# Where GpSimd computes the low half of a gated tile within a slot of the second layer: ahead of the slot's pieces of weights, or behind them

## The chip, the core and the metric

One core of a Trainium2 chip runs the whole program. The metric is the device time of one execution in microseconds. TensorE is called PE here, VectorE DVE, ScalarE ACT, GpSimd POOL and SyncE SP, as in the profile.

## What is computed

```python
state = zeros((B, H, D, D))                                  # B, H, S, D = 4, 8, 768, 48
for t in range(S):
    kt, vt, rt = k[:, :, t], v[:, :, t], r[:, :, t]
    y[:, :, t] = einsum('bhd,bhde->bhe', rt, state + einsum('bhd,bhe->bhde', u * kt, vt))
    state = w[:, :, None] * state + einsum('bhd,bhe->bhde', kt, vt)
x = y as (3072, 384)
p = domain_probs / (domain_probs.sum(-1) + 1e-9)             # 4 experts
x = sum(p[:, e] * (relu(x @ w1[e]) @ w2[e]) for e in range(4))   # first layer, 1024 wide each
h = x @ w_in                                                 # second layer, 2048 wide
out = (h * cos(h)) @ w_out
```

All is float32. To keep that precision on PE, every factor of a product is split into a high half (the value rounded to the matmul's format) and a low half (the rest), and three products are added: high by high, high by low, low by high.

## The kernel before

The 768 steps are cut into 6 chunks of 128; with 4 batches a chunk is 512 columns. Each chunk passes the attention part, the first layer (a stage of kind M, 32 tiles of 128 hidden features) and the second layer (a stage of kind G, 16 tiles). The stages run in the order M0, M1, G0, M2, G1, M3, G2, M4, G3, M5, G4, G5. All tiles in this order are numbered t, k is a tile's number within its stage, and four tiles make a unit that shares one load of weights. "Slot t" is what an engine does in the pass of its loop for tile t. The five engines run their own programs and meet only through semaphores.

In slot t PE does `up(t)` (L1044 to L1076, matmuls on L1074): 9 matmuls, 3 blocks of 128 inputs by 3 products, into a PSUM bank. Then it does `down(t - 3)` (L1078 to L1104, matmuls on L1100), 9 matmuls that add the tile of three slots ago into the output's banks. Before the first tile of a unit `up` waits for all three pieces of that unit's low up weights (`up_rdy`); `down` of a gated tile waits for its low half (`g_lo`). M stages also carry the attention part of a later chunk, in bursts of small matmuls.

For a gated tile ACT copies the product scaled to turns (`turns`, L648), DVE takes the whole turns away (`angle`, L877, L881, L888), ACT takes the cosine (`cosine`, L654, L656), DVE multiplies (`gate`, L871), ACT rounds to the high half `h_hi` (`gated_high`, L661), and POOL subtracts it to give the low half `h_lo` (`gated_low`, L504). The cosine and what follows for tile t are done in slot t+1.

Weights come from memory by SP as raw pieces, a third of a unit each. For each piece ACT makes the high half (`up_high` L616, `dn_high` L623) and POOL the low half (`up_low` L477, `dn_low` L483). In the four slots of a unit n these are, for `up_low`, piece 0, 1 and 2 of unit n+1 in slots 0, 1 and 2, and for `dn_low`, pieces 1 and 2 of unit n in slots 0 and 1 and piece 0 of unit n+1 in slot 3. ACT's order in a gated slot is `turns(t)`, `cosine(t-1)`, its pieces of weights, `gated_high(t-1)`.

Two more things run beside a G stage. In slot k=3 after an M stage DVE weighs the last expert's sums (L859), and POOL adds them to `xacc` in three pieces (`add_expert`, L493). In slots k=5, 7 and 9 of G0 to G3 ACT and DVE split a later chunk's input (`split_x`, L606 and L819), and in G4 in k=6, 8 and 10 that of G5 (`split_x2`).

Of the kernel before, what the change touches and what calls it, by code (L numbers as in the profile page):

```python
# [50 lines left out]
TILE = []  # L51
# [68 lines left out]
def loads_n(P):  # L120

    return 16 * (P if P >= 2 else 1)


def build(nc, k_t, r_t, k_n, v_n, wu, dp, w_up, w_dn, masks, ident, out, p_rows):
    ctx = ExitStack()
    with ctx:
# [83 lines left out]
        def kN(P, gi):  # L211
            return (kN1 if P == 1 else kN0)[gi]
# [25 lines left out]
        def x_of(kind, c):  # L238
            if kind == "M":
                return x0 if c == 0 else x1  # L240
            return x0 if c < NC - 1 else x1
# [83 lines left out]
        def cols(i):  # L325
            return slice(i * WCOLS // PW, (i + 1) * WCOLS // PW)
# [139 lines left out]
        @block.gpsimd  # L466
        def _(pool):
            def scale_kn(P, gi):
                q = 2 * (P % 2) + gi
                pool.wait_ge((kn1_in if P == 1 else kn_in)[gi], 16 if P == 1 else loads_n(P))  # L470
                rows = kN(P, gi)[:, :, 0:PR]
                nc.gpsimd.tensor_tensor(rows, rows, pw_nat[:, q, :].unsqueeze(1).broadcast_to([128, B, PR]),
                                        ALU.mult).then_inc(kst, 1)

            def up_low(n, i):
                pool.wait_ge(up_hi, PW * n + i + 1)
                nc.gpsimd.tensor_tensor(w_split[:, n % 2, UP_LO, cols(i)], wu_raw[:, cols(i)],  # L477
                                        w_split[:, n % 2, UP_HI, cols(i)].bitcast(F32),
                                        ALU.subtract).then_inc(up_rdy, 1)

            def dn_low(n, i):
                pool.wait_ge(dn_hi, PW * n + i + 1)
                nc.gpsimd.tensor_tensor(w_split[:, n % 2, DN_LO, cols(i)], wd_raw[:, cols(i)],  # L483
                                        w_split[:, n % 2, DN_HI, cols(i)].bitcast(F32),
                                        ALU.subtract).then_inc(dn_rdy, 1)

            def add_expert(ce):
                c, e = divmod(ce, E)
                for m in range(KT):
                    pool.wait_ge(ev_m, KT * ce + m + 1)  # L490
                    if e > 1:
                        pool.wait_ge(padd, 9 * c + KT * (e - 2) + m + 1)
                    nc.gpsimd.tensor_tensor(xacc[:, m, :], xacc[:, m, :], stage[:, m, :], ALU.add).then_inc(padd, 1)  # L493

            def x2_low(c, m):
                pool.wait_ge(x2_hi_done, KT * c + m + 1)
                hi, lo = x_of("G", c)
                nc.gpsimd.tensor_tensor(lo[:, m, :], xacc[:, m, :], hi[:, m, :].bitcast(F32),
                                        ALU.subtract).then_inc(x2_ready, 1)

            def gated_low(t):
                g = G_NO[t]
                pool.wait_ge(g_hi, g + 1)
                nc.gpsimd.tensor_tensor(h_lo[t % HB][:, :], ang[t % HB][:, :], h_hi[t % HB][:, :].bitcast(F32),  # L504
                                        ALU.subtract).then_inc(g_lo, 1)

            nc.gpsimd.memset(half0[:, :, :], 0.0).then_inc(cleared, 1)
            nc.gpsimd.memset(half1[:, :, :], 0.0).then_inc(cleared, 1)
            nc.gpsimd.memset(a_sb0[:, :, :], 0.0).then_inc(cleared, 1)
            nc.gpsimd.memset(a_sb1[:, :, :], 0.0).then_inc(cleared, 1)  # L510
            nc.gpsimd.memset(state[:, :, :, :], 0.0).then_inc(cleared, 1)
            nc.gpsimd.memset(pw_dn[:, :, C - 1:C], 1.0).then_inc(pw_chain, 1)
            pool.wait_ge(squares, 8)
            for i in range(7):
                n = 1 << i
                by = w_sq[:, i, :].unsqueeze(2).broadcast_to([128, Q, n])
                pool.wait_ge(pw_chain, i + 1)
                nc.gpsimd.tensor_tensor(pw_dn[:, :, C - 2 * n:C - n], pw_dn[:, :, C - n:C], by,
                                        ALU.mult).then_inc(pw_chain, 1)
            for i in range(PW):  # L520
                up_low(0, i)
            pool.wait_ge(nat_done, 1)
            for P in range(2):
                for gi in range(2):
                    scale_kn(P, gi)
            dn_low(0, 0)

            for t in range(TILES):
                kind, c, k, before = TILE[t]
                n, k4 = divmod(t, FT)  # L530
                if t and TILE[t - 1][0] == "G":
                    gated_low(t - 1)
                if kind == "M":
                    if k in (11, 19, 27) and k > 11:
                        add_expert(E * c + k // 8 - 1)
                    if 1 <= c <= NC - 1 and k in ((6, 7, 8) if c == 1 else (1, 2, 3)):
                        x2_low(c - 1, k - (6 if c == 1 else 1))
                    if c + 1 < NC - 1 and k % 16 in (4, 6):
                        scale_kn(2 * (c + 1) + k // 16, (k % 16 - 4) // 2)
                if k == 3 and t > 3 and TILE[t - 4][0] == "M":  # L540
                    add_expert(E * TILE[t - 4][1] + E - 1)
                if k4 < PW and n + 1 < NU:
                    up_low(n + 1, k4)
                if k4 == 3 and n + 1 < NU:
                    dn_low(n + 1, 0)
                if k4 < 2:
                    dn_low(n, k4 + 1)
            gated_low(TILES - 1)

        @block.scalar  # L550
# [397 lines left out]
        def _(pe):  # L948
# [77 lines left out]
            def burst(t, P, i):  # L1026
                _, c, k, _ = TILE[t]
                if i == 0 and k == 1 and c >= 2:
                    pe.wait_ge(bank_free, FIRST["M", c])
                if i == 0:  # L1030
                    pe.wait_ge(y_done, 2 * P)
                    pe.wait_ge(st_new, 4 * P if P // 2 < NC - 1 else 4 * min(P, PAIRS - 2))
                    if P // 2 == NC - 1 and P % 2:
                        pe.wait_ge(m_act, ma_n(P - 1, 6))
                if i <= 6:
                    level(P, i)
                elif i <= 9:
                    values(P, i - 8)
                else:
                    if P == 1:  # L1040
                        state_sums(0)
                    state_sums(P)
# [155 lines left out]
```

## Time and profile before

| | |
|---|---|
| median of 3 runs | 1445.77 us (1444.57 to 1447.59) |
| the profiled execution's own time | 1445.82 us |
| its span on the core | 1444.0 us |
| PE busy | 1384.9 us, 96% of the span |
| POOL busy | 815.1 us, 56% |
| DVE busy | 763.3 us, 53% |
| ACT busy | 732.2 us, 51% |
| mean granted clock of PE | 0.984 |

The span is what the trace covers; the time of a run has a little more around it. Busy shares are means over stages with different limits. A matmul's end is modelled in the trace, so the idle time of PE in a view is counted from a modelled end; the distance between two starts is the surer measure. A granted clock of 1.00 is PE's higher level, 2.4 GHz, and a stretch at half of it runs at 1.2 GHz.

### The profile page before, as it was taken

How to read it: one execution, taken by the hardware profiler on the slowest of the kernel's cores; microseconds unless marked ns; L12 is line 12 of the kernel's file. 1: busy time of each engine (PE TensorE's matmuls, PEld its weight loads, DVE VectorE, ACT ScalarE, POOL GpSimd, SP SyncE). 2: the span in 40 equal slices, each digit the busy share in tenths (PEclk: the TensorE clock that was granted, in tenths of full speed). 3: DMA queues.
4: the chain of work that ended last, by engine and by line, in shares of the span. 5: the costliest groups of instructions: out<-in, count | busy, mean ns of one | idle time of the engine just before them, and what ended most of it. 6: DMA issues, size and time to landing. Idle time of an engine off the chain costs nothing.

```text
span 1444.0 us, 24006 instructions
## 1 busy us (share of the span) xinstructions
PE 1384.9 (96%) x9104; PEld 1119.4 (78%) x9104; DVE 763.3 (53%) x1090; ACT 732.2 (51%) x1269; POOL 815.1 (56%) x634
## 2 busy tenths in 40 slices
PE   7599999999989999998999999999999899998998
PEld 5488888888867788886788887778888788887786
DVE  9462736454377727356834437762625632226765
ACT  3443444535367534456643537753446653336786
POOL 5133545454477535467744547844546774557785
PEclk9799999999999999999999999999999999999999
DMA  5335333343423353333334242333332343332231
GB/s 181 117 93 158 89 110 118 101 141 91 144 81 88 103 159 89 101 113 103 91 120 135 83 141 83 88 110 114 88 92 82 87 138 102 103 95 81 80 117 37
DMA packets 84161, 153.33 MB, mean 106 GB/s; under 512 B 11216, under 2 KB 11344, under 8 KB 84048
## 3 DMA queue, kind: packets, MB, share of 16 engines
q1 hardware_dynamic: 83904, 151.80, 35.3%
q8 instruction: 73, 1.20, 0.4%
q14 instruction: 40, 0.33, 0.1%
q10 hardware_dynamic: 144, 0.01, 0.0%
HBM read 142.28 MB, written 4.77 MB: 102 GB/s over the span
## 4 chain that ended last, share of the span: by engine, by line
PE 78%; POOL 9%; DVE 5%; ACT 4%; issue 3%; DMA 0%; SPq 0%; POOLq 0%; ACTq 0%; DVEq 0%
PE ps L1074 36%; PE ps L1100 32%; PE ps L987 4%; POOL h_lo L504 3%; POOL w_split L477 3%; POOL w_split L483 2%; PE ps L983 2%; PE ps L1006 1%; POOL xacc L493 1%; PE ps L1010 1%; DVE turn L877 1%; DVE kA L738 1%; ACT h_hi L661 1%; PE ps L974 1%; ACT turn L648 1%
## 5 line engine op out<-in xcount | busy, mean ns | idle before, releaser
L1074 PE MATMUL ps<-x_hi,w_split 128*128 128x512 f32 x1728 | 598.9, 401 | 30.6 <-POOL w_split L477 21.2
L1100 PE MATMUL ps<-h_hi,w_split 128*128 128x512 f32 x1728 | 581.1, 391 | 2.6 <-POOL h_lo L504 1.5
L477 POOL TENSOR_TENSOR w_split<-wu_raw,w_split 128x512 fp32r<-128x512 f32 x216 | 289.6, 1341 | 369.4 <-ACT w_split L616 369.4
L1074 PEld LDWEIGHTS ps<-x_hi,w_split 128*128 128x128 f32 x1728 | 327.3, 189 | 116.0 <-POOL w_split L477 29.3
L1100 PEld LDWEIGHTS ps<-h_hi,w_split 128*128 128x128 f32 x1728 | 325.5, 188 | 75.5 <-issue 6.3
L483 POOL TENSOR_TENSOR w_split<-wd_raw,w_split 128x512 fp32r<-128x512 f32 x216 | 288.3, 1335 | 115.5 <-ACT w_split L623 115.5
L1074 PE MATMUL ps<-x_lo,w_split 128*128 128x512 f32 x864 | 340.3, 394 | 0.0
L641 ACT ACTIVATE h_hi<-ps 128x512 fp32r<-128x512 f32 x192 | 114.8, 598 | 442.9 <-PE ps L1074 442.6
L1100 PE MATMUL ps<-h_lo,w_split 128*128 128x512 f32 x864 | 336.9, 390 | 0.0
L864 DVE SCALAR_TENSOR_TENSOR h_lo<-ps,h_hi 128x512 fp32r<-128x512 f32 x192 | 133.3, 694 | 382.2 <-ACT h_hi L641 382.1
L1100 PEld LDWEIGHTS ps<-h_lo,w_split 128*128 128x128 f32 x864 | 162.6, 188 | 33.4
L504 POOL TENSOR_TENSOR h_lo<-ang,h_hi 128x512 fp32r<-128x512 f32 x96 | 126.6, 1319 | 107.6 <-ACT h_hi L661 107.3
L1074 PEld LDWEIGHTS ps<-x_lo,w_split 128*128 128x128 f32 x864 | 163.9, 190 | 30.2
L877 DVE TENSOR_SCALAR turn<-turn 128x512 f32<-128x512 f32 x96 | 85.4, 889 | 125.4 <-ACT turn L648 125.4
L616 ACT ACTIVATE w_split<-wu_raw 128x512 fp32r<-128x512 f32 x216 | 134.1, 621 | 0.2
L623 ACT ACTIVATE w_split<-wd_raw 128x512 fp32r<-128x512 f32 x216 | 134.1, 621 | 0.0
L751 DVE TENSOR_SCALAR K<-K,w_sq 128x256 f32<-128x256 f32 x144 | 98.9, 712 | 56.1 <-PE ps L987 43.3
L562 ACT ACTIVATE R<-R,w_sq 128x512 f32<-128x512 f32 x84 | 61.8, 737 | 98.9 <-PE ps L987 66.3
L648 ACT ACTIVATE turn<-ps 128x512 f32<-128x512 f32 x96 | 57.2, 596 | 83.6 <-PE ps L1074 82.2
L661 ACT ACTIVATE h_hi<-ang 128x512 fp32r<-128x512 f32 x96 | 60.2, 627 | 52.9 <-DVE ang L871 52.8
L987 PEld LDWEIGHTS ps<-R,K 128*64 128x64 f32 x1920 | 63.6, 141 | 25.7 <-issue 20.4
L987 PE MATMUL ps<-R,K 128*64 128x64 f32 x1920 | 72.3, 229 | 6.3 <-DVE K L751 4.1
(67 smaller groups left out, 1109.4 us busy)
## 6 DMA issues: line engine op xcount, KB each, us to landing
wu_raw<-w_up SPq DMA_DIRECT2D x216, 256.0 KB, 2.7
wd_raw<-w_dn SPq DMA_DIRECT2D x216, 256.0 KB, 2.8
K<-k_t SPq DMA_DIRECT2D x24, 256.0 KB, 3.5
vN<-v_n SPq DMA_DIRECT2D x24, 256.0 KB, 4.6
p_bc<-p_rows SPq DMA_DIRECT2D x24, 256.0 KB, 3.5
kN<-k_n SPq DMA_DIRECT2D x20, 256.0 KB, 5.5
R<-r_t SPq DMA_DIRECT2D x48, 96.0 KB, 2.3
out<-stage SPq DMA_DIRECT2D x5, 768.0 KB, 4.4
```

What stands on the lines that cost most here:

```text
L477: nc.gpsimd.tensor_tensor(w_split[:, n % 2, UP_LO, cols(i)], wu_raw[:, cols(i)], w_split[:, n % 2, UP_HI, cols(i)].bitcast(F32), ALU.subtr ...
L483: nc.gpsimd.tensor_tensor(w_split[:, n % 2, DN_LO, cols(i)], wd_raw[:, cols(i)], w_split[:, n % 2, DN_HI, cols(i)].bitcast(F32), ALU.subtr ...
L504: nc.gpsimd.tensor_tensor(h_lo[t % HB][:, :], ang[t % HB][:, :], h_hi[t % HB][:, :].bitcast(F32), ALU.subtract).then_inc(g_lo, 1)
L616: nc.scalar.activation(w_split[:, n % 2, UP_HI, cols(i)], wu_raw[:, cols(i)], ACT.Copy).then_inc(up_hi, 1)
L623: nc.scalar.activation(w_split[:, n % 2, DN_HI, cols(i)], wd_raw[:, cols(i)], ACT.Copy).then_inc(dn_hi, 1)
L641: nc.scalar.activation(h_hi[t % HB][:, :], ps[:, up_bank(t), :], ACT.Relu).then_inc(relu_done, 1)
L751: nc.vector.tensor_scalar(v, v, w_sq[:, i, q:q + 1], None, ALU.mult).then_inc(k_upd, 1)
L864: nc.vector.scalar_tensor_tensor(h_lo[t % HB][:, :], ps[:, up_bank(t), :], 0.0, h_hi[t % HB][:, :].bitcast(F32), ALU.max, ALU.subtract).th ...
L877: nc.vector.tensor_scalar(n, n, -ROUND, None, ALU.add).then_inc(g_int, 1)
L987: last = nc.tensor.matmul(ps[rows, at_bank, col:col + HC], K[q][:, a, rows], moving[:, :, :, 1, :], start=True, stop=True)
L1074: last = nc.tensor.matmul(ps[:, up_bank(t), :], w, x[:, i, :], start=i == 0 and j == 0, stop=i == KT - 1 and j == 2)
L1100: last = nc.tensor.matmul(ps[:, 2 + m, :], w, h[t % HB][:, :], start=first and j == 0, stop=final and j == 2)
```

## The change

In POOL's loop over the tiles `gated_low(t - 1)` stood at the front of slot t. Now it stands at the back of the slot wherever tile t is gated too, behind the slot's `add_expert`, `up_low` and `dn_low`. In the first slot of an M stage that follows a G stage it stays at the front.

```diff
--- before
+++ after
@@ -528,9 +528,9 @@
             for t in range(TILES):
                 kind, c, k, before = TILE[t]
                 n, k4 = divmod(t, FT)
-                if t and TILE[t - 1][0] == "G":
-                    gated_low(t - 1)
                 if kind == "M":
+                    if k == 0 and before == "G":
+                        gated_low(t - 1)
                     if k in (11, 19, 27) and k > 11:
                         add_expert(E * c + k // 8 - 1)
                     if 1 <= c <= NC - 1 and k in ((6, 7, 8) if c == 1 else (1, 2, 3)):
@@ -545,6 +545,8 @@
                     dn_low(n + 1, 0)
                 if k4 < 2:
                     dn_low(n, k4 + 1)
+                if kind == "G" and TILE[t - 1][0] == "G":
+                    gated_low(t - 1)
             gated_low(TILES - 1)
```

POOL in stage G0, from the low half of tile k=2 to the piece of weights that PE needs for its slot k=8. `h_lo` has four buffers, 56 to 59 for k=0 to 3 and again; L477 and L483 are pieces of weights, L493 is `add_expert`. Before:

```order
L504 TENSOR_TENSOR h_lo_58<-ang_62,h_hi_54 128x512
L493 TENSOR_TENSOR xacc<-xacc,stage 128x512 x3
L483 TENSOR_TENSOR w_split<-wd_raw,w_split 128x512
L504 TENSOR_TENSOR h_lo_59<-ang_63,h_hi_55 128x512
L477 TENSOR_TENSOR w_split<-wu_raw,w_split 128x512
L483 TENSOR_TENSOR w_split<-wd_raw,w_split 128x512
L504 TENSOR_TENSOR h_lo_56<-ang_60,h_hi_52 128x512
L477 TENSOR_TENSOR w_split<-wu_raw,w_split 128x512
L483 TENSOR_TENSOR w_split<-wd_raw,w_split 128x512
L504 TENSOR_TENSOR h_lo_57<-ang_61,h_hi_53 128x512
L477 TENSOR_TENSOR w_split<-wu_raw,w_split 128x512
```

The same place now:

```order
L493 TENSOR_TENSOR xacc<-xacc,stage 128x512 x3
L483 TENSOR_TENSOR w_split<-wd_raw,w_split 128x512
L504 TENSOR_TENSOR h_lo_58<-ang_62,h_hi_54 128x512
L477 TENSOR_TENSOR w_split<-wu_raw,w_split 128x512
L483 TENSOR_TENSOR w_split<-wd_raw,w_split 128x512
L504 TENSOR_TENSOR h_lo_59<-ang_63,h_hi_55 128x512
L477 TENSOR_TENSOR w_split<-wu_raw,w_split 128x512
L483 TENSOR_TENSOR w_split<-wd_raw,w_split 128x512
L504 TENSOR_TENSOR h_lo_56<-ang_60,h_hi_52 128x512
L477 TENSOR_TENSOR w_split<-wu_raw,w_split 128x512
L504 TENSOR_TENSOR h_lo_57<-ang_61,h_hi_53 128x512
```

Each low half has moved behind the two or four pieces of its slot; ahead of the last L477 stands one low half less.

POOL in slots k=9 and k=10 of G0, up to the last piece of weights for PE's slot k=12. Before:

```order
L504 TENSOR_TENSOR h_lo_56<-ang_60,h_hi_52 128x512
L477 TENSOR_TENSOR w_split<-wu_raw,w_split 128x512
L483 TENSOR_TENSOR w_split<-wd_raw,w_split 128x512
L504 TENSOR_TENSOR h_lo_57<-ang_61,h_hi_53 128x512
L477 TENSOR_TENSOR w_split<-wu_raw,w_split 128x512
```

The same place now:

```order
L477 TENSOR_TENSOR w_split<-wu_raw,w_split 128x512
L483 TENSOR_TENSOR w_split<-wd_raw,w_split 128x512
L504 TENSOR_TENSOR h_lo_56<-ang_60,h_hi_52 128x512
L477 TENSOR_TENSOR w_split<-wu_raw,w_split 128x512
L504 TENSOR_TENSOR h_lo_57<-ang_61,h_hi_53 128x512
```

The last L477 now stands ahead of the low half of tile k=9 instead of behind it. The other engines' orders are as before.

## Rows read from the trace of the kernel before

**Rows 1.** The page's part 1: busy us, share of the span, instructions.

```profile
PE 1384.9 (96%) x9104; PEld 1119.4 (78%) x9104; DVE 763.3 (53%) x1090; ACT 732.2 (51%) x1269; POOL 815.1 (56%) x634
```

**Rows 2.** Waits, whole run: waiter, releaser, us in total, times, longest.

```profile
POOL h_lo L504 <- ACT h_hi L661: 107.3, 54, 5.1
...
PE ps L1074 <- POOL w_split L477: 21.2, 10, 2.8
...
PE ps L1100 <- POOL h_lo L504: 1.5, 2, 1.1
```

**Rows 3.** Timeline of PE in G0: start, duration, line, operation, idle before and releaser.

```profile
391.39 0.39 PE L1074 MATMUL ps<-x_hi,w_split 128*128 128x512 f32 x1
...
395.47 0.39 PE L1074 MATMUL ps<-x_hi,w_split 128*128 128x512 f32 x1
...
411.25 0.39 PE L1100 MATMUL ps<-h_hi,w_split 128*128 128x512 f32 x1
...
421.66 0.40 PE L1100 MATMUL ps<-h_hi,w_split 128*128 128x512 f32 x1
424.80 0.50 PE L1074 MATMUL ps<-x_hi,w_split 128*128 128x512 f32 x1 [2.73 <-POOL w_split L477]
...
442.63 0.39 PE L1100 MATMUL ps<-h_hi,w_split 128*128 128x512 f32 x1
444.70 0.50 PE L1074 MATMUL ps<-x_hi,w_split 128*128 128x512 f32 x1 [1.69 <-POOL w_split L477]
```

**Rows 4.** Stretches behind the first stall, G0 to G4: busy, then granted clock.

```profile
424.80:430.30 5.50, 5.50 (x17) 4.38 (x18) 2.92 (x4) 2.13 (x5) 2.87 (x2) 0.69 0.35 95
659.90:665.40 5.50, 5.50 (x17) 4.37 (x18) 3.31 (x4) 2.51 (x6) 2.85 (x2) 0.69 0.34 95
894.80:900.30 5.50, 5.50 (x24) 4.57 (x25) 3.98 (x5) 3.18 (x7) 2.88 (x2) 1.00 0.36 97
1125.90:1131.40 5.50, 5.48 (x18) 4.43 (x19) 2.65 (x3) 1.80 (x4) 2.88 (x2) 0.72 0.37 98
1330.00:1335.50 5.50, 5.50 (x17) 4.40 (x18) 1.62 (x4) 2.17 (x4) 2.52 (x2) 0.69 0.30 92
```

**Rows 5.** Timeline of POOL in G0, columns as in rows 3.

```profile
403.61 1.29 POOL L477 TENSOR_TENSOR w_split<-wu_raw,w_split 128x512 fp32r<-128x512 f32 x1
407.24 1.29 POOL L504 TENSOR_TENSOR h_lo<-ang,h_hi 128x512 fp32r<-128x512 f32 x1 [2.34 <-ACT h_hi L661]
...
416.37 1.77 POOL L483 TENSOR_TENSOR w_split<-wd_raw,w_split 128x512 fp32r<-128x512 f32 x1
...
423.46 1.28 POOL L477 TENSOR_TENSOR w_split<-wu_raw,w_split 128x512 fp32r<-128x512 f32 x1
...
439.56 1.48 POOL L483 TENSOR_TENSOR w_split<-wd_raw,w_split 128x512 fp32r<-128x512 f32 x1
441.95 1.29 POOL L504 TENSOR_TENSOR h_lo<-ang,h_hi 128x512 fp32r<-128x512 f32 x1 [0.91 <-ACT h_hi L661]
443.20 1.45 POOL L477 TENSOR_TENSOR w_split<-wu_raw,w_split 128x512 fp32r<-128x512 f32 x1
```

**Rows 6.** Timeline of ACT in G0: high halves of up weights, and turns.

```profile
417.31 0.61 ACT L616 ACTIVATE w_split<-wu_raw 128x512 fp32r<-128x512 f32 x1
...
436.96 0.58 ACT L648 ACTIVATE turn<-ps 128x512 f32<-128x512 f32 x1
...
438.73 0.61 ACT L616 ACTIVATE w_split<-wu_raw 128x512 fp32r<-128x512 f32 x1
...
441.78 0.58 ACT L648 ACTIVATE turn<-ps 128x512 f32<-128x512 f32 x1
```

**Rows 7.** Timeline of DVE in G0: whole turns (L877), the last expert's sums (L859).

```profile
390.18 0.43 DVE L877 TENSOR_SCALAR turn<-turn 128x512 f32<-128x512 f32 x1 [3.39 <-ACT turn L648]
...
401.83 1.88 DVE L859 TENSOR_TENSOR stage<-ps,p_bc 128x512 f32<-128x512 f32 x3
403.63 1.55 DVE L877 TENSOR_SCALAR turn<-turn 128x512 f32<-128x512 f32 x1
```

## The prediction

> **What bounds the kernel now.** Read first the busy line of the page: PE is busy for 96% of the span, GpSimd for 56% [rows 1]. So GpSimd has time enough on average, and only what it hands to PE too late can cost anything. The second view is the list of waits. The one large wait of PE in the body of the run is for the low weights of L477: 10 times, 21.2 us together, 2.8 us the longest; for the low half h_lo of a gated tile PE waits only twice, 1.5 us [rows 2]. The third view is PE's timeline. An undisturbed slot (nine up and nine down matmuls) takes 395.47 − 391.39 = 4.08 us, 0.23 us for each matmul [rows 3]. In stage G0 PE stalls at 424.80 and at 444.70, the first up matmul of slots k=8 and k=12, where a new unit of weights begins [rows 3]. Ten waits are two in each of G0 to G4; the four later stages repeat G0 at the same two slots (each stretch of [rows 4] begins where its stage's first stall ends). G5 has none, since no layer-1 stage ends just ahead of it and add_expert does not run in it.
>
> The fourth view is GpSimd's timeline in G0. After the piece of L477 that began at 403.61 it sits idle until 407.24, 2.34 us, for the high half of tile 2 (its own wait for h_hi is 107.3 us over the run [rows 2]). Though add_expert's input was there by 401.83 + 1.88 = 403.71 [rows 7], it stands behind that wait. From 407.24 to 423.46 + 1.28 = 424.74 GpSimd then works without a pause, 13 pieces, 1.35 us each, and the last of them is the one that PE waits for [rows 5]. The second stall has a shorter story: GpSimd is free at 439.56 + 1.48 = 441.04, waits 0.91 us for h_hi, does h_lo, and only then the weights' piece, from 443.20 [rows 5]; ScalarE had that piece's high half ready at 438.73 + 0.61 = 439.34 [rows 6].
>
> **What the change does there, and the sum.** Nothing is added or removed; of each gated slot's GpSimd work, h_lo moves from the front to the back. A slot's first wait on GpSimd is then for the high half of a weights' piece (L616 or L623) in place of h_hi (L661), and h_lo is queued behind it, with PE's down matmuls two slots on as the one who waits. ScalarE makes the weights' high halves ahead of h_hi in each slot, so nothing that GpSimd waits for first now comes later than what it waited for before. The first slot of the next layer-1 stage, and the last two tiles of the program, keep their order. No DMA is issued on GpSimd. SyncE's reloads of the raw weights wait for the same pieces, which come earlier or at the same place.
>
> *First stall.* I replay GpSimd from 403.61 + 1.29 = 404.90 with 1.35 us for a piece. It has add_expert (3 pieces) at once, then dn_low 0, h_lo 2, up_low 0, dn_low 1, h_lo 3, up_low 1, dn_low 2, h_lo 4, up_low 2: 12 pieces, 16.2 us, done at 421.1. The high half for the last is ready at 417.31 + 0.61 = 417.92 [rows 6]. PE wants it at 421.66 + 0.23 = 421.89 [rows 3]. So the stall goes, by 0.8 us: 2.34 us of idle time and one piece of h_lo are out of GpSimd's way.
>
> *What is late next.* In the same replay h_lo 2 ends at 404.90 + 5 × 1.35 = 411.65, and PE takes it up with the down matmuls that begin at 411.25 [rows 3]. That is a new wait of about 0.45 us with the semaphore's delay; behind it h_lo 3 and h_lo 4 follow every 4 pieces, as the slots do, so it is paid once a stage. 5 × 0.45 = 2.3 us. Its bounds are nothing (had GpSimd 0.1 us less for a piece) and the 2.7 us of two displaced pieces.
>
> *Second stall.* From up_low 2 at 421.1 to that of the next unit GpSimd has 10 pieces, 13.5 us, and PE four slots, 16.3 us; GpSimd is ahead. ScalarE's high half limits instead. PE ends the up matmuls of k=10 at about 421.9 + 0.45 + 2 × 4.08 + 2.04 + 0.17 = 432.7; from the start of a turn to the end of that unit's high half pass 439.34 − 436.96 = 2.4 us [rows 6], then 1.35 us on GpSimd: 436.5, against PE at 438.7. The loop of ScalarE and VectorE can run late: in a slot with split_x the next turn came 441.78 − 436.96 = 4.82 us later [rows 6], 0.74 us over PE's slot. Three such slots are 2.2 us, which just uses the margin up. I count the stall as gone.
>
> *Idle time.* 21.2 us, and as the view counts from a matmul's modelled end, 0.18 us at 424.80 (424.80 − 421.66 − 0.23 = 2.91, shown as 2.73) and 0.15 us at 444.70 (1.84, shown as 1.69) on top, 0.17 a time: 1.7 us.
>
> *The clock.* Right behind the first stall the granted clock falls to 0.69, 0.69, 0.72 and 0.69 over 5.5 us in G0, G1, G3 and G4, so a stretch at the lower of the two levels, 1.2 GHz; G2 keeps 1.00 [rows 4]. The lost cycles are 5.5 × (0.31 + 0.31 + 0.28 + 0.31) = 6.7 us. What precedes each is the 2.7 us pause; without it I expect no such stretch. Bounds: 0 and 6.7.
>
> Sum: 21.2 + 1.7 + 6.7 − 2.3 = 27.3 us. G5 and the layer-1 stages are put at no change: the 21.2 us hold no wait of theirs, and in G5 h_lo has no add_expert ahead of it. The profiled execution took 1445.82 us, the median is 1445.77, so both give **1418.5 us**.
>
> **Rivals.** *The port.* L877 on VectorE took 0.43 us at 390.18, where GpSimd idled, and 1.55 us at 403.63, beside GpSimd's piece [rows 7]. GpSimd will now idle less at the places where L877 comes. If L877 is held back in most slots, the loop of ScalarE and VectorE takes the three 0.74 us of its split slots out on PE: 3 × 0.74 × 5 = 11.1 us, 1429.6 us. For it: the loop had the stalls to catch up in, and they go. Against it: the slots without split_x still let it gain, and h_hi of tile 2 now meets no idle GpSimd at all. The Trainium skill, "SBUF — State Buffer", section "Who interferes with whom", says that of VectorE and GpSimd whoever issues first has the shared pair for the whole instruction and the other fully blocks; by that rule this rival is the case to expect, and 1429.6 us its time. The 1.55 us agree with it.
>
> *The second stall stays.* It hangs on a margin between 0 and 2.2 us. Five times about 1.7 us, 8.5 us: 1427.0 us.
>
> *Slower: h_lo becomes PE's wait.* The same blocking the other way round: GpSimd's pieces next to VectorE's stretch (the one at 416.37 took 1.77 us [rows 5]). From the idle end to the second unit stand 12 + 10 pieces in each of 5 stages, and once GpSimd is behind, h_lo, now the last in its slot, is late for the down matmuls by all of it. At 1.75 us a piece that is 22 × 0.4 × 5 = 44 us, 1462 us. It overtakes the gain from 27.3 / 110 = 0.25 us on, at a mean of 1.60 us. Against it: the 13 pieces of the busiest stretch average 1.35 us [rows 5], and VectorE's work does not grow.
>
> **The numbers.** Forecast (1414 to 1423) 0.64; the port 0.18; the second stall stays 0.10; slower 0.04; 0.04 that all is taken up elsewhere and the time stands. A measurement of this kernel can tell about 0.2% from no change, 2.9 us. The forecast and its first two rivals are all faster by more than that. The range begins at 1414: with no new wait the sum is 1416.2, and the three runs of before spread over 3.0 us. It ends at 1430, which takes in the port and the second stall; outside it are the last two cases and the edges of the others.
>
> **What would show it.** In the waits, PE's L1074 for L477 falls from 10 times and 21.2 us to at most a few tenths each; PE's L1100 for h_lo L504 rises to some 2 us. GpSimd's idle time for h_hi falls well below 107.3 us, that for ScalarE's L616 rises. The granted clock shows no dip in G0 to G4. GpSimd's line after up_low of k=2 goes straight into xacc. I am wrong if PE waits for h_lo at more than one slot a stage, or if turns follow each other at over 4.08 us to the end of a stage.

## The result, and the profile after

| | before | changed |
|---|---|---|
| median | 1445.55 us (1444.57 to 1447.59, 4 runs) | 1412.04 us (1411.73 to 1412.43, 4 runs) |
| profiled execution, its span | 1445.82, 1444.0 us | 1411.73, 1409.9 us |
| G0, G1, G2 | 73.94, 72.51, 70.92 us | 66.96, 65.84, 65.84 us |
| G3, G4, G5 | 72.30, 73.67, 74.07 us | 65.87, 67.42, 72.99 us |

The changed kernel is faster, ratio 0.9767 with a 95% interval of 0.975 to 0.9783: 33.5 us, where 27.3 were forecast, and 2 us below the range. A stage's length is the distance between the starts of its first up matmul and the next stage's, in PE's timeline (G5: to the start of the last matmul). A slot's length, below, is the distance between the starts of its first up matmul and the next slot's. The six G stages give 437.41 − 404.92 = 32.5 us of the span's 34.1. Nearly all of the other 1.6 lies ahead of G0, whose first matmul starts at 387.31 before and at 385.58 after, where the two programs are the same; three of the experiments, also the same up to there, start it at 385.59, 386.35 and 387.23. So I don't count them for the change. The line numbers of PE, ACT and DVE are 2 higher in the changed kernel.

The page's part 1 of the changed kernel, which answers to [rows 1]:

```profile
PE 1372.3 (97%) x9104; PEld 1116.5 (79%) x9104; DVE 767.9 (54%) x1090; ACT 730.2 (52%) x1269; POOL 809.8 (57%) x634
```

Its waits, which answer to [rows 2]. PE's 10 waits for L477 are no longer in the list, and POOL's wait for h_hi is a fifth of what it was:

```profile
POOL w_split L477 <- ACT w_split L618: 403.2, 158, 26.4
...
POOL h_lo L504 <- ACT h_hi L663: 21.6, 20, 2.8
...
PE ps L1102 <- POOL h_lo L504: 1.1, 2, 0.7
```

PE's timeline, at the down matmuls of slot k=5 of G0 and at the first up matmul of k=8, which answer to [rows 3]. The unit of k=8 follows its predecessor 0.23 us later, where 3.14 us lay between them before:

```profile
409.17 0.39 PE L1076 MATMUL ps<-x_hi,w_split 128*128 128x512 f32 x1
409.39 0.39 PE L1102 MATMUL ps<-h_hi,w_split 128*128 128x512 f32 x1
...
419.37 0.39 PE L1102 MATMUL ps<-h_hi,w_split 128*128 128x512 f32 x1
419.60 0.39 PE L1076 MATMUL ps<-x_hi,w_split 128*128 128x512 f32 x1
```

The stretches from the start of slot k=8 in G0 to G4, columns as in [rows 4]. The granted clock is 1.00 in all five:

```profile
419.60:425.10 5.50, 5.50 (x26) 4.57 (x25) 4.73 (x6) 4.71 (x10) 3.56 (x3) 1.00 0.28 90
647.86:653.36 5.50, 5.50 (x26) 4.56 (x25) 4.65 (x6) 4.71 (x9) 3.62 (x3) 1.00 0.30 89
876.19:881.69 5.50, 5.50 (x26) 4.56 (x25) 4.65 (x6) 4.71 (x9) 3.63 (x3) 1.00 0.31 90
1102.35:1107.85 5.50, 5.50 (x26) 4.56 (x25) 4.61 (x6) 4.71 (x9) 3.68 (x3) 1.00 0.31 91
1300.75:1306.25 5.50, 5.50 (x26) 4.56 (x25) 4.48 (x7) 4.41 (x9) 3.39 (x3) 1.00 0.16 51
```

POOL's timeline in G0, which answers to [rows 5]: h_lo 0, up_low 2, h_lo 1, add_expert without a pause, then h_lo 2 and the piece that PE needs for k=8:

```profile
398.15 1.48 POOL L504 TENSOR_TENSOR h_lo<-ang,h_hi 128x512 fp32r<-128x512 f32 x1
399.61 1.27 POOL L477 TENSOR_TENSOR w_split<-wu_raw,w_split 128x512 fp32r<-128x512 f32 x1
400.85 1.28 POOL L504 TENSOR_TENSOR h_lo<-ang,h_hi 128x512 fp32r<-128x512 f32 x1
402.10 3.97 POOL L493 TENSOR_TENSOR xacc<-xacc,stage 128x512 f32<-128x512 f32 x3
...
407.29 1.48 POOL L504 TENSOR_TENSOR h_lo<-ang,h_hi 128x512 fp32r<-128x512 f32 x1
...
416.87 1.48 POOL L477 TENSOR_TENSOR w_split<-wu_raw,w_split 128x512 fp32r<-128x512 f32 x1
```

add_expert starts 402.10 − 385.58 = 16.52 us into the stage. The prediction's replay had it at 404.90 − 387.31 = 17.59.

### The profile page after: what moved, and what is told of

The parts are those of the page before. It is cut to its first block, busy times and chain, and to the rows that moved or that the text cites. A ratio compares the mean times of both kernels' runs of the same rounds, so it can differ in the third digit from the quotient of the medians.

```text
span 1409.9 us, 24006 instructions
## 1 busy us (share of the span) xinstructions
PE 1372.3 (97%) x9104; PEld 1116.5 (79%) x9104; DVE 767.9 (54%) x1090; ACT 730.2 (52%) x1269; POOL 809.8 (57%) x634
## 4 chain that ended last, share of the span: by engine, by line
PE 83%; DVE 9%; issue 4%; ACT 3%; POOL 0%; SPq 0%; DMA 0%; POOLq 0%; ACTq 0%; DVEq 0%
PE ps L1076 38%; PE ps L1102 35%; PE ps L989 4%; DVE turn L879 3%; DVE ps L883 2%; DVE ang L873 2%; PE ps L985 2%; PE ps L1012 1%; PE ps L1008 1%; ACT turn L650 1%; DVE kA L740 1%; PE ps L976 1%; PE ps L953 1%; PE ps L1024 0%; DVE x_lo L821 0%
## 5 line engine op out<-in xcount | busy, mean ns | idle before, releaser
L1076 PE MATMUL ps<-x_hi,w_split 128*128 128x512 f32 x1728 | 592.5, 397 | 9.5 <-DVE x_lo L821 8.0
L477 POOL TENSOR_TENSOR w_split<-wu_raw,w_split 128x512 fp32r<-128x512 f32 x216 | 281.9, 1305 | 404.2 <-ACT w_split L618 403.2
L483 POOL TENSOR_TENSOR w_split<-wd_raw,w_split 128x512 fp32r<-128x512 f32 x216 | 280.6, 1299 | 136.3 <-ACT w_split L625 136.3
L504 POOL TENSOR_TENSOR h_lo<-ang,h_hi 128x512 fp32r<-128x512 f32 x96 | 135.1, 1408 | 22.3 <-ACT h_hi L663 21.6
L879 DVE TENSOR_SCALAR turn<-turn 128x512 f32<-128x512 f32 x96 | 90.6, 944 | 93.4 <-ACT turn L650 93.4
L989 PEld LDWEIGHTS ps<-R,K 128*64 128x64 f32 x1920 | 64.0, 143 | 26.7 <-issue 21.2
```

What stands on the lines that cost most here:

```text
L879: nc.vector.tensor_scalar(n, n, -ROUND, None, ALU.add).then_inc(g_int, 1)
L989: last = nc.tensor.matmul(ps[rows, at_bank, col:col + HC], K[q][:, a, rows], moving[:, :, :, 1, :], start=True, stop=True)
L1076: last = nc.tensor.matmul(ps[:, up_bank(t), :], w, x[:, i, :], start=i == 0 and j == 0, stop=i == KT - 1 and j == 2)
```

## Experiments

### add_expert first, nothing else

```diff
+                if kind == "G" and k == 3 and TILE[t - 4][0] == "M":
+                    add_expert(E * TILE[t - 4][1] + E - 1)
                 if t and TILE[t - 1][0] == "G":
                     gated_low(t - 1)
...
-                if k == 3 and t > 3 and TILE[t - 4][0] == "M":
+                if kind == "M" and k == 3 and t > 3 and TILE[t - 4][0] == "M":
```

> The order of before with one move: in slot k=3 of a gated stage add_expert goes ahead of the low half of tile 2; everywhere else the low half still stands at the front. Theory A (the up weights' last piece is late because it stands behind a low half whose high half ScalarE makes only after the piece's own): filling GpSimd's idle 2.34 us is not enough, since in slot k=6 the last piece still waits for h_hi of tile 5; the stall at k=8 stays above 1 us, the one at k=12 stays at 1.5 us or more, and the time is 1433 to 1443 us. Theory B (add_expert's late start is the cause, the order of the other slots is not): the stall at k=8 falls by 2.3 us to about 0.5 us in G0 to G4, the clock's dips go with it, the stall at k=12 stays: 1445.6 - 5 x 2.3 - 6.7 = 1427.4 us.

Measured: 1436.08 us, ratio 0.9921 (0.9901 to 0.9942), 11.5 us of gain against 1447.63 for the kernel before, measured beside it. The lines are PE's timeline, the two stalls of G0 and then of G1:

```profile
421.82 0.50 PE L1076 MATMUL ps<-x_hi,w_split 128*128 128x512 f32 x1 [1.93 <-POOL w_split L477]
...
441.52 0.50 PE L1076 MATMUL ps<-x_hi,w_split 128*128 128x512 f32 x1 [1.45 <-POOL w_split L477]
...
655.42 0.50 PE L1076 MATMUL ps<-x_hi,w_split 128*128 128x512 f32 x1 [1.98 <-POOL w_split L477]
...
673.69 0.50 PE L1076 MATMUL ps<-x_hi,w_split 128*128 128x512 f32 x1 [1.66 <-POOL w_split L477]
```

The first stall falls by only 0.8 us in G0 to G3 (to 0.39 us in G4), the second stays. Theory A's stalls are the ones seen, and theory B is out: 2.3 us of add_expert's delay are not 2.3 us of the stall. By PE's starts slot k=7 is 1.1 us shorter in G0 to G3 and 2.2 in G4, 6.6 in all; another 4.6 us are slot k=8 in G1, G3 and G4, where the clock now stays up. No run takes the work of add_expert itself away, so why G5 has no such stall stays open.

### The last piece first, nothing else

```diff
+                late = kind == "G" and k in (6, 10)
-                if t and TILE[t - 1][0] == "G":
+                if t and TILE[t - 1][0] == "G" and not late:
                     gated_low(t - 1)
...
                     dn_low(n, k4 + 1)
+                if late:
+                    gated_low(t - 1)
```

> The order of before with one move: in slots k=6 and k=10 alone the last piece of low up weights goes ahead of the low half; add_expert still stands behind the low half of tile 2. Theory A: the stall at k=12 goes (1.7 us with its restart), the one at k=8 shrinks by one piece, 1.35 us, to about 1.5 us: 1445.6 - 5 x (1.7 + 1.35) = 1430.3 us with the clock's dips as before, 1423.6 us without them. Theory B: the stall at k=8 hardly moves (under 0.5 us), the dips stay: 1437 us or more. On the clock: if a pause of 1.5 us at k=8 is too short to be followed by the lower level, no stretch under 1.00 is left in G0 to G4.

Measured: 1426.15 us, ratio 0.986 (0.9838 to 0.9881). PE's timeline, stalls of G0:

```profile
422.60 0.51 PE L1077 MATMUL ps<-x_hi,w_split 128*128 128x512 f32 x1 [1.51 <-POOL w_split L477]
...
456.65 0.50 PE L1077 MATMUL ps<-x_hi,w_split 128*128 128x512 f32 x1 [1.12 <-POOL w_split L477]
```

The stall at k=8 is the forecast 1.5 us, that at k=12 is gone in G0 to G3, and the granted clock stays at 1.00 in G0 to G4. What theory A had not seen is a third stall at the next stage's first tile, 1.1 us (1.7 behind G4): slot k=14 had kept its low half in front, and with PE no longer held up at k=12 that is where the same order makes itself felt.

### Both moves

The two diffs above together, with k=14 in the list of the second.

> The order of before with both moves of the first two experiments: add_expert ahead of the low half in slot k=3, and the last piece of up weights ahead of the low half in slots k=6, 10 and 14. If the two things that the change moved are these (one displaced low half ahead of the last piece, and the idle time ahead of add_expert), no stall of PE for weights over 0.3 us is left at k=8 and k=12 or at the stage's end, the granted clock is 1.00 in G0 to G4, and the time is within 3 us of the changed kernel, 1412 to 1415 us. If the order in the other slots (k4=0, 1 and 3) carries part of the gain, stalls of 0.5 us and more stay and the time is 1417 us or more.

Measured: 1423.41 us, ratio 0.9837 (0.9823 to 0.985). POOL's timeline in G0, slots k=7 and k=8, and PE's at k=12:

```profile
424.67 1.29 POOL L504 TENSOR_TENSOR h_lo<-ang,h_hi 128x512 fp32r<-128x512 f32 x1 [2.35 <-ACT h_hi L666]
...
430.02 1.30 POOL L504 TENSOR_TENSOR h_lo<-ang,h_hi 128x512 fp32r<-128x512 f32 x1 [2.35 <-ACT h_hi L666]
431.27 1.49 POOL L477 TENSOR_TENSOR w_split<-wu_raw,w_split 128x512 fp32r<-128x512 f32 x1
```

```profile
439.68 0.50 PE L1079 MATMUL ps<-x_hi,w_split 128*128 128x512 f32 x1 [1.83 <-POOL w_split L477]
```

The stall at k=8 is gone, but that at k=12 is back, 1.8 us in G0 to G3. So the order in the slots that this kernel leaves as it was, k=2 and all with k4=0, 1 or 3, carries some 10 us of the change's gain (ratio 0.9837 against 0.9767); this run doesn't tell them apart. With h_lo in front GpSimd idles 2.35 us in slot k=7, which has one piece behind it, and 2.35 us in slot k=8, while the two pieces behind it stood ready: ScalarE's halves for them were done at 427.40 and 427.92. Then it works without a pause up to the piece that PE waits for. Its idle time for h_hi is 85.8 us over the run here, against 21.6 in the changed kernel.

The stretches behind the stall at k=12 in G0 to G3 show the granted clock fall again, to 0.69 in G2 and G3:

```profile
439.70:445.20 5.50, 5.50 (x24) 4.56 (x25) 4.79 (x6) 4.44 (x9) 3.15 (x3) 1.00 0.25 87
669.70:675.20 5.50, 5.50 (x24) 4.57 (x25) 4.81 (x6) 4.44 (x9) 3.15 (x3) 1.00 0.32 89
899.70:905.20 5.50, 5.50 (x17) 4.39 (x18) 4.33 (x6) 4.11 (x8) 3.16 (x3) 0.69 0.31 91
1128.60:1134.10 5.50, 5.50 (x17) 4.39 (x18) 4.18 (x6) 3.96 (x8) 3.16 (x3) 0.69 0.32 90
```

### The first two slots put back

```diff
+                early = kind == "G" and k in (1, 2)
+                if early:
+                    gated_low(t - 1)
                 if kind == "M":
...
-                if kind == "G" and TILE[t - 1][0] == "G":
+                if kind == "G" and TILE[t - 1][0] == "G" and not early:
                     gated_low(t - 1)
```

> The changed kernel with slots k=1 and k=2 of the gated stages put back to the old order, so that GpSimd comes to add_expert when it did in the replay of the prediction (after the low half of tile 1 and the last piece, 16.3 us into the stage instead of 15.3). If the forecast new wait was missed because the replay began 1.07 us too late, it appears here: PE waits 0.3 to 0.8 us for h_lo of tile 2 in slot k=5 of G0 to G4, and the time is 1413.5 to 1416 us. If it was missed because GpSimd's pieces are shorter than the 1.35 us of the replay, slot k=5 stays at 4.08 us and the time at 1412.0 us.

Measured: 1412.9 us (1412.28 to 1414.14), ratio 0.9768 (0.975 to 0.9786), which the changed kernel's own ratio does not tell apart, and below the 1413.5 to 1416 us expected; the profile does tell them apart. POOL's timeline in G0, and PE's in slot k=5:

```profile
402.10 1.29 POOL L477 TENSOR_TENSOR w_split<-wu_raw,w_split 128x512 fp32r<-128x512 f32 x1
403.35 3.98 POOL L493 TENSOR_TENSOR xacc<-xacc,stage 128x512 f32<-128x512 f32 x3
...
408.73 1.30 POOL L504 TENSOR_TENSOR h_lo<-ang,h_hi 128x512 fp32r<-128x512 f32 x1
```

```profile
409.48 0.39 PE L1079 MATMUL ps<-x_hi,w_split 128*128 128x512 f32 x1
410.18 0.47 PE L1105 MATMUL ps<-h_hi,w_split 128*128 128x512 f32 x1 [0.32 <-POOL h_lo L504]
```

add_expert starts 403.35 − 385.80 = 17.55 us into the stage, as in the replay, and the new wait is there: 410.18 − 409.48 − 0.23 = 0.47 us, the forecast 0.45. G1 to G3 show it too (0.27 to 0.34 us of idle time), G4 does not. Slot k=5 is 0.55 to 0.60 us longer in G0 to G3, and slot k=7 0.14 to 0.21, so the wait is not paid only once. The time hardly rises all the same: slots k=10 and k=11 are at 4.08 us here, and M2, M3 and M4 are 0.4 us shorter each.

### split_x spread

```diff
-                    if c <= NC - 3 and k in (5, 7, 9):
-                        split_x(c + 2, (k - 5) // 2)
+                    if c <= NC - 3 and k in (5, 8, 11):
+                        split_x(c + 2, (k - 5) // 3)
```

The same on DVE.

> The changed kernel with split_x of G0 to G3 in slots k=5, 8 and 11 instead of 5, 7 and 9, on ScalarE and VectorE alike. If the 0.36 us by which slots k=10 and 11 of G0 to G3 exceed 4.08 us in the changed kernel are the loop of ScalarE and VectorE, which runs late by 0.7 to 1 us for each slot with split_x and has too little time between them, they go, in the profile's slots, by 4 x 0.36 = 1.4 us: 1410.6 us. If they are GpSimd's, they stay and the time with them.

Measured: 1412.37 us, ratio 0.9763 (0.9746 to 0.978); no gain. Slots k=10 and 11 fall to 4.08 to 4.11 us, but k=14 is now 0.27 to 0.39 us over 4.08. In G1 the up matmuls of k=14 and k=15 start 677.33 − 672.89 = 4.44 us apart:

```profile
672.89 0.39 PE L1076 MATMUL ps<-x_hi,w_split 128*128 128x512 f32 x1
...
677.33 0.39 PE L1076 MATMUL ps<-x_hi,w_split 128*128 128x512 f32 x1
```

The loss follows the split_x in the last slot of a unit (k=7, k=11): the low half of that tile is made in the next slot, behind two pieces of weights, two slots before PE needs it. PE's `down` of tile 11 begins 0.15 us after that low half is done, as `down` of tile 7 does in the changed kernel. That the loss needs both, a late loop and two pieces ahead, is how I read this and not shown by itself; the expectation that more room for split_x would take it away was wrong.

### Towards a faster kernel

Each of these three adds its edit to the kernel ahead of it, the first to the changed kernel. In G4 `up` for k=2 and k=3 waits for `gate` of two tiles before; slots k=1 and k=2 are 0.81 and 1.19 us over 4.08 in the changed kernel.

```diff
-                elif k < 4 and before == "M" and c + 2 < NC:
+                elif k < 4 and before == "M" and c + 2 >= NC:
+                    pass
+                elif k < 4 and before == "M":
```

> The changed kernel without the waits of up for k=2 and k=3 of G4 on gate of two tiles before (the banks it writes there were last used by the attention part, which has ended by then). Theory: these waits make slots k=1 and 2 of G4 0.81 and 1.19 us longer than 4.08; without them both are 4.08 and the time is 1412.0 - 2.0 = 1410.0 us. Rival: the lateness moves to the down matmuls of the same tiles, which wait for h_lo; then slots k=4 to 6 grow and the time stays at 1412 us.

Measured: 1410.33 us (1409.84 to 1411.3), ratio 0.9749 (0.9735 to 0.9762). Slots k=1 and 2 of G4 are 4.08 us, and nothing grows behind them.

```diff
+        warm = sb("warm", [128, 1])
...
             act.dma_start(wu_sb[:, :, :], wu).then_inc(wu_in, 16)
+            act.wait_ge(chain, 1)
+            nc.scalar.activation(warm[:, :], half_pi[:, :], ACT.Sin)
```

> The kernel of b1 with one sine on a single column at ScalarE's start, so that the table that cosine needs is the only one loaded, at the start. Theory: the load of 1.28 us goes from slot k=1 of G0, whose slot k=3 falls from 5.4 to 4.3 us, and the first load no longer stands ahead of ScalarE's first work in the attention part, up to 1.28 us more: 1410.0 - 1.2 to 2.5 = 1407.5 to 1408.8 us. Rival: both loads are covered by other work; 1410 us.

Measured: 1409.18 us (1408.44 to 1410.41), ratio 0.9742 (0.9728 to 0.9755). ACT's timeline has one load of a table, at the start, and G0's slot k=3 falls from 5.45 to 4.25 us:

```profile
1.17 1.28 ACT L557 ACT_TABLE_LOAD   x1 [1.17 <-PEq L1196]
5.21 0.20 ACT L557 ACTIVATE warm<-half_pi 128x1 f32<-128x1 f32 x1 [2.76 <-DVE half_pi L898]
```

A second gain at the start does not show beyond the spread of G0's start, and the time is 0.4 us above the 1407.5 to 1408.8 expected.

```diff
+                low = kind == "G" and TILE[t - 1][0] == "G"
+                if low and k >= 8:
+                    gated_low(t - 1)
                 if k4 < 2:
                     dn_low(n, k4 + 1)
-                if kind == "G" and TILE[t - 1][0] == "G":
+                if low and k < 8:
                     gated_low(t - 1)
```

> The kernel of b2 with, from slot k=8 of a gated stage on, the low half between the piece of up weights and that of down weights, which PE needs last. Theory: the 0.25 and 0.11 us that PE waits in slots k=10 and 11 of G0 to G3 are h_lo behind two pieces while ScalarE is late from split_x; one piece less ahead of it takes them away: 4 x 0.36 = 1.4 us less than b2. Rival: GpSimd then idles for h_hi ahead of the down piece and the lateness shows at k=12 or later, as it moved to slot k=14 when split_x was spread; no change from b2.

Measured: 1409.6 us (1408.82 to 1409.98), ratio 0.9742 (0.9729 to 0.9755), no different from the one above. Slots k=10 and 11 are 4.08 us, k=12 grows by 0.15 to 0.2: the rival, in part. G0 to G3 are 0.2 to 0.3 us shorter each, but M2, M3 and M4 behind G0, G1 and G2 are 0.5 to 0.6 us longer, all in slot k=1. So the fastest version adds the two changes ahead of this one to the changed kernel, about 3 us less than its 1412.04.

## Why the prediction was wrong by its size

**Both stalls go, and the clock's dips with them.** This held. Slots k=7, 8 and 11 of G0 to G4, which hold the stalls and the dips behind them, are 30.5 us shorter in all by PE's starts; the prediction's idle time, modelled ends and clock made 29.6.

**"What is late next" failed.** This step charged 0.45 us a stage, 2.3 us in all, for h_lo 2 in slot k=5. It cost nothing there: h_lo 2 was done at 407.29 + 1.48 = 408.77, and PE came to it at 409.39. The replay began at 404.90, the time of the kernel before, but the change moves the low halves of slots k=1 and k=2 as well, and there GpSimd also idled for h_hi, as the timeline of the kernel before shows at the low half of tile 0:

```profile
398.42 1.30 POOL L504 TENSOR_TENSOR h_lo<-ang,h_hi 128x512 fp32r<-128x512 f32 x1 [5.13 <-ACT h_hi L661]
```

It reaches add_expert 1.07 us earlier, and that is more than the wait. Putting those two slots back brought the wait, at 0.47 us. So its size followed from the replay; the replay's start was wrong. Of the bounds, nothing to 2.7 us, the lower was right for slot k=5.

PE does wait for h_lo in other slots, k=10 and k=11 of G0 to G3, which the prediction did not have: 0.25 and 0.11 us in G1 to G3, 1.4 us in all. In G1 the low half of tile 7 is done at 656.56 + 1.49 = 658.05, and PE takes it up 0.36 us after the matmul ahead, not 0.23:

```profile
656.56 1.49 POOL L504 TENSOR_TENSOR h_lo<-ang,h_hi 128x512 fp32r<-128x512 f32 x1
...
657.83 0.39 PE L1076 MATMUL ps<-x_hi,w_split 128*128 128x512 f32 x1
658.19 0.47 PE L1102 MATMUL ps<-h_hi,w_split 128*128 128x512 f32 x1
```

Waits this short are not in the list of waits. By the prediction's own sign, a wait for h_lo at more than one slot a stage, this part of it was wrong.

**"No change" elsewhere failed too, and cost most.** G5 gained 1.1 us, and the slots of G0 to G4 other than k=7, 8 and 11 gained 0.9 us. The prediction took PE's 21.2 us for L477 and its two waits for h_lo as all the waiting in the old order, and put the rest at nothing. Two kinds of short waits were missing, some 4.5 us with the slower first matmuls behind a wait. One is PE's for h_lo in slots k=6 and k=7 of G0 to G3, which were longer than 4.08 us by 0.10 to 0.19 and, beside the stall, by 0.26 to 0.34. In G0 of the kernel before the low half of tile 4 is done at 418.10 + 1.49 = 419.59, and PE takes it up 0.46 us after the matmul ahead:

```profile
418.10 1.49 POOL L504 TENSOR_TENSOR h_lo<-ang,h_hi 128x512 fp32r<-128x512 f32 x1
...
419.28 0.39 PE L1074 MATMUL ps<-x_hi,w_split 128*128 128x512 f32 x1
419.74 0.47 PE L1100 MATMUL ps<-h_hi,w_split 128*128 128x512 f32 x1
```

For the other kind I read PE's row for L477 in the waits of the kernel before and left out that of the loads of weights, in the same view:

```profile
PEld ps L1074 <- POOL w_split L477: 29.3, 22, 3.2
```

It has 22 waits where PE's has 10. At the others, at k=4 of G0 to G3 and at the first up matmul behind each of G0 to G4, and in G5 at k=4, 8 and 12, the piece came late for the load of weights but hardly for the matmuls: slots of G5 at a unit's start and just ahead of one took 4.18 to 4.22 us instead of 4.08. This row too is gone in the changed kernel. Of G5's 1.1 us these make 0.7; the other 0.4 are at the program's end, where PE's two waits for h_lo went from 1.5 to 1.1 us.

These make the 5.2 us between 27.3 and 32.5: 4.5 of short waits (1.2 in slot k=7, 2.2 in slots k=4, 6, 12 and 15 of G0 to G4, 1.1 in G5; at k=12 it is the slower start behind the stall), 0.2 more for the clock, 0.9 as h_lo cost 1.4 and not 2.3, less 0.4 by which k=3 of G0, k=2 of G4 and k=14 grew. The last us up to the medians' 33.5 stays open. The runs of the kernel before spread more (1444.33 to 1447.73 beside the last four kernels) than those of the changed one, and its dips come in some executions of a stage and not in others, as G2 in [rows 4] shows; the one profiled had four.

**The second stall** was rightly counted as gone. In G0 the last piece was done at 433.88 + 1.47 = 435.35, 0.84 us ahead of PE (0.85 in G1 to G3, 1.42 in G4), between the 0 and 2.2 us that the prediction allowed:

```profile
433.88 1.47 POOL L477 TENSOR_TENSOR w_split<-wu_raw,w_split 128x512 fp32r<-128x512 f32 x1
...
436.19 0.39 PE L1076 MATMUL ps<-x_hi,w_split 128*128 128x512 f32 x1
```

**The port** did what its rival said on VectorE, hardly on PE. L879 took 944 ns in the mean against 889 for L877 before, and around a slot with split_x in G1 turns started 647.44 − 642.30 = 5.14 us apart, more than the 4.82 of [rows 6]:

```profile
642.30 0.58 ACT L650 ACTIVATE turn<-ps 128x512 f32<-128x512 f32 x1
...
644.03 1.52 DVE L879 TENSOR_SCALAR turn<-turn 128x512 f32<-128x512 f32 x1
...
647.44 0.58 ACT L650 ACTIVATE turn<-ps 128x512 f32<-128x512 f32 x1
```

PE lost 0.36 us a stage, not 2.2. `down` comes three slots behind `up`, so part of the loop's lateness never reaches PE: the turn at 647.44, that of tile 7, came 1.85 us after the start of its last up matmul, where 0.43 us is usual, and PE's slot k=10, which takes up its low half, grew by 0.25 us. In slot k=6 of G1 L879 took 1.52 us beside a piece on GpSimd, as L877 did there before, against 0.43 where GpSimd idled [rows 7]. The exclusive lock on the shared port pair that the Trainium skill states in "SBUF — State Buffer", section "Who interferes with whom", agrees with that. The 1429.6 us of the rival did not come. **h_lo as PE's bound** and **no change** did not come either: PE's listed waits for h_lo fell to 1.1 us, both at the program's end, and the short ones of slots k=10 and k=11 are the 1.4 us above.

## What to carry to other kernels

An engine that serves two others in order should have its work in the order in which its inputs come: here ScalarE made the weights' halves first, and a queue that began with the later input idled first and was late afterwards. Removing one such wait uncovers the next one of the same order, so the parts of such a change don't add up: the first two experiments gained 11.5 and 21.5 us, both moves together 23.5. Replay the whole stage from the first slot that the change touches, not from the first stall. Read the waits of PE's loads of weights beside those of its matmuls, and compare slot lengths by PE's starts: short waits came to some 4.5 us here.

## What was unexpected of the hardware

Pauses of PE that differ by a few tenths of a us were not alike in what followed. Behind pauses shown as 2.6 to 2.8 us the granted clock fell in four of five stages, at 1.93 to 1.99 us in one of four, at 1.82 to 1.83 us in two of four, at 1.07 to 1.69 us in none of twenty (the second stalls of the kernel before and of the first experiment, all of the second experiment's). Each fall made the slot behind the pause 1.4 to 1.6 us longer, nearly as much as the shorter of these pauses themselves, and the same pause in the same place was followed by one in some stages and not in others.
